# Token slots by 64 with paired groups, signals ahead of a gather, a later weight load and blocks closed without a drain

## What was changed

Places within an expert are split by 64 and not by 128: the block of 64 is found by rounding (multiply by 1/64, then add and subtract a large number), and `where` has six columns of pairs for the six blocks. `slot` has 64 columns a group, so that two groups fill one product's 128 columns: 12 products, each with 48 columns on the other side, of which the halves on the diagonal count. VectorE sums each half (`parts`) and adds low and high parts to the list. In the first routing the sum with a penalty, which is zero there, is left out and a signal takes its step. GpSimd gives 40 signals on a semaphore that nobody waits for, one after another, before it waits for the first token list. The first load of the second weights (`w2s`) waits for the third gathered tile, not for the first. Both blocks are closed without GpSimd's drain.

```diff
@@ -49,6 +49,7 @@
 QUAD = 32
 FOUND_AT = 64
 WARM_UP = 13
+FETCHED = 40
 HALVES = (slice(0, G // 2), slice(G // 2, G))
 NRAW = 10
 NW1 = 3
@@ -57,7 +58,7 @@
 EARLY_LOWS = 5
 MID_AFTER = (1, 3, 5)
 LATE_LOWS = 4
-STEPS = 68
+STEPS = 69
 START_STEPS = 7
 
 
@@ -321,7 +322,7 @@
             body((G - 2, 0), (G - 1, 1), None, None)
             body((G - 1, 1), None, None, None)
 
-        with nc.Block() as block:
+        with nc.Block(no_gpsimd_drain=True) as block:
             def chunk(x, b, c):
 
                 x = chunks(x)
@@ -1180,8 +1181,8 @@
     marks = sb("marks", [P, E], BF16)
     highest = sb("highest", [P, 1])
     level_rows = sb("level_rows", [QUAD, NTH])
-    slot = sb("slot", [P, G, P], BF16)
-    above = slot[:].rearrange("p g n -> p (g n)")[:, 0:G * NTH].rearrange("p (g n) -> p g n", n=NTH)
+    slot = sb("slot", [P, G, NTH], BF16)
+    above = slot[:]
     extremes = sb("extremes", [P, 3])
     edge = sb("edge", [P, 3, G])
     between = sb("between", [P, E, G], BF16)
@@ -1200,7 +1201,8 @@
     mine = sb("mine", [P, G], BF16)
     my_token = sb("my_token", [P, G, 2])
     pos = sb("pos", [P, 3, G])
-    where = sb("where", [P, G, TT, 2], BF16)
+    where = sb("where", [P, G, 2 * TT, 2], BF16)
+    parts = sb("parts", [NTH, 2, TT, 2])
     expert_id = sb("expert_id", [P, 1], U32)
     tok_next = sb("tok_next", [P, TT], U32)
     tok_s = sb("tok_s", [P, TT], U32)
@@ -1290,7 +1292,12 @@
         n, step, ask, answer = route_counts(dve, r)
         by_token = lambda x: x.rearrange("p e g -> p g e")
 
-        step(v.tensor_tensor(masked, scores, to_each_g(penalty[:]), ALU.add))
+        if alone:
+            masked = scores
+            dve.sem_inc(rt_step, 1)
+            n[0] += 1
+        else:
+            step(v.tensor_tensor(masked, scores, to_each_g(penalty[:]), ALU.add))
         step(v.tensor_reduce(best[:], by_token(masked), AX.X, ALU.max))
         if alone:
             yield
@@ -1417,18 +1424,17 @@
             yield n[1]
         answer()
         place = ps_r[:, 0:G]
-        v.tensor_scalar(pos[:, 0, :], place, float(P + 1), float(P), ALU.is_ge, ALU.mult)
-        step(v.tensor_scalar(pos[:, 1, :], place, float(2 * P + 1), float(P), ALU.is_ge, ALU.mult))
-        step(v.tensor_tensor(pos[:, 2, :], pos[:, 0, :], pos[:, 1, :], ALU.add))
-        v.scalar_tensor_tensor(pos[:, 0, :], place, -1.0, pos[:, 2, :], ALU.add, ALU.subtract)
-        for i in range(TT):
-            ins = v.scalar_tensor_tensor(where[:, :, i, :], pos[:, 2, :].unsqueeze(2).broadcast_to([P, G, 2]),
-                                         float(P * i), my_token[:], ALU.is_equal, ALU.mult)
+        step(v.tensor_scalar(pos[:, 0, :], place, 1.0 / NTH, -(NTH / 2 + 0.5) / NTH, ALU.mult, ALU.add))
+        step(v.tensor_scalar(pos[:, 1, :], pos[:, 0, :], ROUND, ROUND, ALU.add, ALU.subtract))
+        v.scalar_tensor_tensor(pos[:, 2, :], pos[:, 1, :], -float(NTH), place, ALU.mult, ALU.add)
+        for i in range(2 * TT):
+            ins = v.scalar_tensor_tensor(where[:, :, i, :], pos[:, 1, :].unsqueeze(2).broadcast_to([P, G, 2]),
+                                         float(i), my_token[:], ALU.is_equal, ALU.mult)
         step(ins)
         yield n[1]
         for gs in HALVES:
-            ins = v.tensor_tensor(slot[:, gs, :], iota[:].unsqueeze(1).broadcast_to([P, G // 2, P]),
-                                  pos[:, 0, gs].unsqueeze(2).broadcast_to([P, G // 2, P]), ALU.is_equal)
+            ins = v.tensor_tensor(slot[:, gs, :], iota[:, 1:NTH + 1].unsqueeze(1).broadcast_to([P, G // 2, NTH]),
+                                  pos[:, 2, gs].unsqueeze(2).broadcast_to([P, G // 2, NTH]), ALU.is_equal)
             if gs is HALVES[0]:
                 if alone:
                     ins.then_inc(half_asked, 1)
@@ -1437,9 +1443,13 @@
         yield n[1]
         answer()
         dve.wait_ge(s["idx_taken"], after("idx_taken", r, 1, back=1))
-        with nc.allow_low_precision(reason="whole numbers below 3072"):
-            v.tensor_reduce(tok_next[:], ps_r[:, 0:2 * TT].rearrange("p (c k) -> p c k", k=2), AX.X, ALU.add
-                            ).then_inc(s["idx_ready"], 1)
+        found = lambda b: ps_r[b * NTH:(b + 1) * NTH, b * 4 * TT:(b + 1) * 4 * TT].rearrange("p (c k) -> p c k", k=2)
+        for b in range(2):
+            ins = v.tensor_reduce(parts[:, b, :, :].rearrange("p t h -> p (t h)"), found(b), AX.X, ALU.add)
+        step(ins)
+        for h in range(2):
+            ins = v.tensor_tensor(tok_next[h * NTH:(h + 1) * NTH, :], parts[:, 0, :, h], parts[:, 1, :, h], ALU.add)
+        ins.then_inc(s["idx_ready"], 1)
         if alone:
             keep_given()
             keep_counts()
@@ -1497,11 +1507,12 @@
         nc.tensor.matmul(ps_r[:, 0:G], ones[:], before[:, 0, :], start=False, stop=True).then_inc(s["answered"], 1)
         yield
         first_half()
-        for g in range(G):
-            if alone and g == G // 2:
+        for j in range(G // 2):
+            if alone and j == G // 4:
                 asked()
-            mm = nc.tensor.matmul(ps_r[:, 0:2 * TT], slot[:, g, :], where[:, g, :, :].rearrange("p c k -> p (c k)"),
-                                  start=(g == 0), stop=(g == G - 1))
+            mm = nc.tensor.matmul(ps_r[:, 0:8 * TT], pairs[:, j, :],
+                                  where[:, 2 * j:2 * j + 2, :, :].rearrange("p b c k -> p (b c k)"),
+                                  start=(j == 0), stop=(j == G // 2 - 1))
         mm.then_inc(s["answered"], 1)
         yield
 
@@ -1518,7 +1529,7 @@
         sp.dma_start(w1s[:], rows_of(w1)).then_inc(m_sem["w1_gathered"], 16)
         sp.wait_ge(s["w2_low"], after("w2_low", r, FT1, back=1))
         if first:
-            sp.wait_ge(x_gathered[0], 16)
+            sp.wait_ge(x_gathered[TT - 1], 16)
         sp.dma_start(w2s[:, 0:2, :], rows_of(w2)[:, 0:2, :]).then_inc(m_sem["w2_gathered"], 16)
         sp.dma_start(w2s[:, 2:FT1, :], rows_of(w2)[:, 2:FT1, :]).then_inc(m_sem["w2_rest"], 16)
 
@@ -1644,7 +1655,8 @@
                 pool.sem_inc(pool_pass, 1)
                 piece_low(i, homes[i])
             pool.wait_ge(w_low, EARLY_LOWS)
-            pool.sem_inc(pool_pass, 1)
+            for _ in range(FETCHED):
+                pool.sem_inc(pool_pass, 1)
             gather_tokens(pool, 0)
             split_weights(0, MID_AFTER)
             for i in range(NPIECE - LATE_LOWS, NPIECE):
```

## The program it belongs to

```python
def _moe_ref(x, w_gate, w1, w2):
    logits = x @ w_gate                    # 3072 x 8
    order = np.argsort(-logits.flatten())
    for idx in order:
        tok, e = (int(idx) // E, int(idx) % E)
        if assigned[tok] >= 0 or counts[e] >= cap:   # cap = 384
            continue
        assigned[tok] = e
        counts[e] += 1
    for e in range(E):
        mask = assigned == e
        out[mask] = np.maximum(x[mask] @ w1[e], 0.0) @ w2[e]

def _moe2_ref(x, w_a, w_b, w_out):
    return ((x @ w_a) * (x @ w_b)) @ w_out
```

## Baseline

| what | value |
| --- | --- |
| median of 3 runs | 1169.05 us (1168.32 to 1172.24) |
| profiled execution, its own time | 1171.36 us |
| its span in the trace | 1169.6 us |
| granted TensorE clock, mean | 0.968 |
| TensorE busy | 1070.6 us (92%) |
| VectorE busy | 836.2 us (71%) |
| ScalarE busy | 515.9 us (44%) |
| GpSimd busy | 485.0 us (41%) |
| routing comparison, 768 elements (L1282) | 1104 ns mean, x80 |

### One profiled run, no edit

One profiled execution on the slowest core, in us unless ns is written; L12 is line 12 of the kernel. 1 busy time (PEld: TensorE's weight loads), 2 busy tenths in 40 slices (PEclk: granted clock), 3 DMA queues, 4 the chain that ended last, 5 costly groups with the idle time before them and its releaser, 6 DMA issues.

```text
span 1169.6 us, 36612 instructions
## 1 busy us (share of the span) xinstructions
PE 1070.6 (92%) x14221; PEld 982.5 (84%) x14221; DVE 836.2 (71%) x1741; ACT 515.9 (44%) x962; POOL 485.0 (41%) x480
## 2 busy tenths in 40 slices
PE   1799999999999943899999999999999999999996
PEld 1577777777777732899999999999999999999996
DVE  5789999999999857785775774775774874874221
ACT  6667777777777440322422423423323323323321
POOL 6566766666776432731512502402502502502400
PEclk9999999999999865999999999999999999999998
DMA  6233333444433352113012022021021030030000
GB/s 129 56 85 86 82 73 81 87 87 87 87 84 76 77 176 71 59 32 125 0 49 99 2 67 78 7 86 55 7 106 35 13 114 20 13 114 21 21 1 21
DMA packets 171922, 75.20 MB, mean 64 GB/s; under 512 B 148336, under 2 KB 166512, under 8 KB 171888
## 3 DMA queue, kind: packets, MB, share of 16 engines
q1 hardware_dynamic: 168816, 65.30, 21.5%
q0 software_dynamic: 3072, 9.44, 2.5%
HBM read 65.29 MB, written 9.44 MB: 64 GB/s over the span
## 4 chain that ended last, share of the span: by engine, by line
PE 57%; DVE 4%; issue 2%; DMA 0%; POOL 0%; ACT 0%; DVEq 0%; POOLq 0%; ACTq 0%
PE tb L1912 26%; PE acc L1559 7%; PE acc L1561 7%; PE acc L1560 7%; PE tb L1559 2%; PE tb L1561 2%; PE tb L1560 2%; DVE slot L1282 1%; PE ps_r L1473 1%; PE tb L1542 0%; PE tb L1865 0%; PE ps_r L1503 0%; PE tb L1866 0%; DVE thr L1274 0%; PE tb L1869 0%
## 5 line engine op out<-in xcount | busy, mean ns | idle before, releaser
L1738 ACT CAST ab_high<-ab 128x384 fp32r<-128x384 f32 x96 | 49.2, 513 | 232.6 <-DVE ab L1821 216.6
L1607 POOL TENSOR_TENSOR w_low<-w1s,w_high 128x384 fp32r<-128x384 f32 x64 | 65.6, 1034 | 151.6 <-ACT w_high L1683 151.5
L1821 DVE TENSOR_TENSOR ab<-tb,a_sb 128x384 f32<-128x384 f32 x96 | 53.3, 556 | 96.3 <-PE tb L1912 91.0
L1532 POOL DMA_INDIRECT xg<-x_rows,tok_next x24 | 23.4, 975 | 222.0 <-issue 192.7
L1912 PE MATMUL tb<-x_high,wb_high 128*128 128x384 f32 x288 | 99.6, 346 | 0.0
L1912 PE MATMUL tb<-x_high,wa_high 128*128 128x384 f32 x288 | 97.4, 338 | 0.0
L1559 PE MATMUL acc<-wo_high,ab_high 128*128 128x384 f32 x288 | 97.0, 337 | 0.4 <-DVE ab_low L1824 0.4
L1824 DVE TENSOR_TENSOR ab_low<-ab,ab_high 128x384 fp32r<-128x384 f32 x96 | 54.1, 564 | 60.1 <-ACT ab_high L1738 60.1
L1912 PE MATMUL tb<-x_high,wa_low 128*128 128x384 f32 x288 | 97.0, 337 | 0.0
L1561 PE MATMUL acc<-wo_high,ab_low 128*128 128x384 f32 x288 | 96.5, 335 | 0.0
L1560 PE MATMUL acc<-wo_low,ab_high 128*128 128x384 f32 x288 | 96.5, 335 | 0.0
(11 more groups left out here) (313 smaller groups left out, 3086.1 us busy)
## 6 DMA issues: line engine op xcount, KB each, us to landing
w1s<-in_moe_w SPq DMA_DIRECT2D x8, 1536.0 KB, 6.4
w2s<-in_moe_w SPq DMA_DIRECT2D x8, 1152.0 KB, 9.4
a_re_in<-in_a_re SPq DMA_DIRECT2D x32, 192.0 KB, 3.2
a_im_in<-in_a_im SPq DMA_DIRECT2D x32, 192.0 KB, 3.7
qk<-in_q SPq DMA_DIRECT2D x26, 192.0 KB, 2.7
qk<-in_k SPq DMA_DIRECT2D x26, 192.0 KB, 3.1
vv<-in_v SPq DMA_DIRECT2D x48, 96.0 KB, 2.8
x_rows<-ysb SPq DMA_DIRECT2D x24, 192.0 KB
```

Source lines behind the costliest of these rows:

```text
L1607: nc.gpsimd.tensor_tensor(w1p[1][:, f % NW1, :, :], w1_tile(f), w1p[0][:, f % NW1, :, :].bitcast(F32), ALU.subtract).then_inc(s["w1_low"], 1)
L1821: nc.vector.tensor_tensor(ab[:, f % 2, :], tb[(2 * f + 1) % 4][:, 0:CAP], a_sb[:, f % 2, :], ALU.mult).then_inc(s["ab_made"], 1)
```

## Expected

TensorE was taken to bound the eight rounds, one unoverlapped chain the time before them. 2.2 + 1.5 + 2.2 + 0.5 = 6.4 us if the fetch is hidden, 4.2 us if not, likeliest near 6: 1163.2 us, range 1160.3 to 1166.8.

## Measured

The edit saved 0.90% of the run time.

The changed kernel takes 1158.47 us (median of 6, 1156.99 to 1163.64) against 1169.11 us for six runs of before. The ratio is 0.9910 (95% interval 0.9887 to 0.9934), so 10.5 us less (7.7 to 13.2). The forecast was 1163.2 us, 5.9 us less. The profiled execution took 1158.38 us, its span is 1156.4 us, and the mean granted clock is 0.976. That of before had a span of 1169.6 us; it was itself 2.3 us above its median, so the 13.2 us between the two traces are more than the change is worth.

The account below looks back on a forecast made before the run.

Parts of the forecast that it names:

- GpSimd's drain at the end of the program: Closing of the second block, after the last scatter: leaving out GpSimd's drain was to give perhaps 0.5 us.
- The drain in the middle: Closing of the first block: GpSimd is done early there, so leaving out its drain was given no gain.
- The gap ahead of the first gather: First token list to first gather, 3.20 us: 40 signals may hide an instruction fetch, 2.2 us, 6 in 10, 1.3 us on average.
- The second weights last: Third gather: 1.2 us come back, but weights leave some 2.5 us later and ScalarE may wait as long; net nothing.
- The first routing: Chain before the first round: halved comparison 1.7 us less, with smaller gains and costs together 1.5 us.
- The rounds: Last routing products of a round, 12 for 24: some 0.31 us less each, in seven rounds 2.2 us.

## Looking back

### Why the prediction was wrong

**The direction was right, the size was not: 5.9 us were forecast and 10.5 us measured. The main cause of the gain is GpSimd's drain at the end of the program, 4.0 us, which I put at 0.5 us.** With this drain alone put back, the kernel took 1164.7 us, 4.4 us more by the ratios, and from the last scatter to the end of the span stood 6.94 us as before (6.93 us), against 2.94 us. Of them the drain itself, one instruction in the trace's records, takes 3.99 us, and it starts only when the last scatter has landed, so nothing hides it. The trace of before had it in plain sight: the last scatter starts at 1162.67 and lands 2.6 us later, at 1165.3, and the span ends at 1169.6. I never set the last row of work against the span, and put 0.5 us there without a row to take it from.

**The drain in the middle: nearly nothing by itself, as forecast, but not without effect.** With it put back, 0.49 us pass from GpSimd's last constant to ScalarE's first copy, 0.40 us without it. So the drain doesn't have one price: 0.1 us where GpSimd had sent no transfers of its own in the block, 4.0 us behind eight rounds of gathers and scatters. That these transfers make the difference was not tried. What the forecast had no term for is that this drain is also one instruction of GpSimd's program, and taking it out closes the gap of the next paragraph.

**The gap ahead of the first gather: 2.3 us, for the 2.2 us forecast, but the signals were not needed for it.** I had said that 40 signals in an idle wait might move a first fetch of instructions ahead, with 6 in 10. The gap is the time from the end of the first token list to the start of the first gather, and four cases were measured:

| | 40 signals | one signal |
| --- | --- | --- |
| first block closed without the drain | 1.08 us | 1.08 us |
| first block closed with the drain | 1.09 us | 4.15 us (before: 3.35 us) |

Either part alone closes the gap, so that the number came out right is in part luck. The cases differ in how many instructions GpSimd has ahead of the gather, 745 in the traces' records without the drain and 746 with it, and the gap went from 1.08 us to 4.15 us with that one more; 38 or 39 beyond, with 40 signals, it is short again. What fits all of them is that GpSimd gets its instructions in blocks, and that in the kernel before the edge of a block lay at the gather. The packets of the one instruction queue fit it: one of them falls into the gap where the gap is long; it comes 11 us ahead of the list where 40 signals stand before the wait, and behind the gather's start where only the drain is gone. The Trainium skill, "Runtime: NRT & Kernel Launch", section "Instruction fetch mechanics", says that an engine's instructions are refilled in blocks of 256 and that the cost of crossing an edge is mostly hidden. The placing by blocks agrees with these runs, though none shows a block's size; the hiding does not, if the reading is right, for then an edge right behind a long wait cost 2.3 to 3.1 us. The position of the edge itself was not read anywhere, nor which engine the packet is for; both are inferred from the packets, the counts and the four cases. Shown is that neither the drain nor the lack of signals makes the gap by itself, and that putting in the drain, one instruction of 0.05 us, can open 3.1 us of it; that the place of the gather in the program decides it and that a fetch fills it is argued.

**The second weights last: forecast as nothing net, worth 1.1 us.** The first half was right: with the weights still sent after the first tile (and the drain in the middle back) the third gather took 4.06 us and another 0.4 us went by up to the last product; with them last it took 3.06 us. The second half failed. I had taken it that ScalarE would wait for the late weights about as long as was won. They leave at 461.95, 0.1 us behind the third tile, and are there after 3.01 us, where the kernel before has 4.4 us at the least for this load, and ScalarE waits 1.08 us for them:

```profile
464.87 0.96 PE L1881 MATMUL tb<-x_low,w_high 128*128 128x384 f32 x3
464.98 0.93 ACT L1706 CAST w_high<-w2s 128x384 fp32r<-128x384 f32 x2 [1.08 <-DMA w2s<-in_moe_w]
...
465.86 0.49 ACT L1732 ACTIVATE hid_high<-tb 128x384 fp32r<-128x384 f32 x1
```

The first hidden layer's high parts still begin 4.0 us behind the turning of the third tile (461.86), as before (469.98 to 474.00), because the product they read ends only then. The row of the kernel before:

```profile
474.00 0.49 ACT L1720 ACTIVATE hid_high<-tb 128x384 fp32r<-128x384 f32 x1 [1.03 <-PE tb L1869]
```

The second layer's first product comes 5.79 us behind the turning in both. The wait fell into time in which ScalarE had nothing to do. It was close: the product ends at 465.83 and ScalarE's casts of the weights at 465.91, so there was no room for weights that come later still.

**The first routing: 1.4 us, for 1.5 us forecast.** With all of the routing put back it took 37.95 us for 36.53 us.

**The rounds: 1.1 us, for 2.2 us forecast.** The term was read rightly in one place, 0.30 us less for the last products of each of seven routings. What it left out is that the rest of a round became longer. The last round has no routing, and from its turning to its last product it takes 86.38 us in every kernel with slots by 64 and 86.08 us before; with slots by 128 put back it is 86.09 us (all from the turning of its first tile). The pitch of the others fell by 0.2 us and not by 0.3 us. Set against each other product by product, the last round loses its 0.3 us in the stretch of hidden layers (1068 to 1095 us), evenly, some 0.002 us on each of about 160 products. So the change of the slots and the routing causes it; by what way, no run tells.

**The rest.** The terms give 4.0 + 2.3 + 1.4 + 1.1 + 1.1 = 9.9 us of the 10.5 us, and the difference is well within the interval. A sum that leaves attention out, from VectorE's first sum behind it to the end of the span, shows each part in one number:

| kernel | us |
| --- | --- |
| before | 747.9 |
| changed | 738.0 |
| changed, the drain at the end back | 742.0 |
| changed, all routing as before | 740.6 |
| changed, one signal | 738.1 |
| changed, the signals at the start of the block | 738.1 |
| changed, the drain in the middle back and one signal | 741.3 |
| changed, the drain in the middle back, 40 signals, second weights after the first tile | 739.3 |

Each is the trace of one execution.

The 3.7 us by which attention ends earlier in one trace is no part of it: attention is the same code, and its last logits came between 416.8 and 421.5 us in the eight traces, 418.87 with one signal and 421.50 with the first drain back.

### What to carry to other kernels

Set the last row of work and its landing against the end of the span before costing anything else: what stands there with no work in it is on the path in full, and a closing drain can be most of it. A gap of 3 us that the profile calls issue, behind a long wait of an engine, may be an instruction fetch; look for an instruction packet in it, and know that an edit that adds or removes a single instruction ahead of it can open or close it. When two parts of a change might each do the same, try them apart, both with and without the other: here each alone closed the gap, and taking out one at a time from the changed kernel showed nothing. A transfer may be put behind a more urgent one at no cost where its reader has to wait for something else anyway; price it by that reader's next input, not by the transfer.

### What the hardware showed that I had not expected

- GpSimd's drain at a block's end took 4.0 us at the end of the program, beginning when its last transfer had landed, and 0.05 us after attention.
- One more instruction of GpSimd ahead of a gather (the drain; 746 recorded for 745) made the gap before the gather 4.15 us for 1.08 us, behind a wait of some 12 us; 38 more still closed it again. An instruction fetch in the gap is the likely reason, not a shown one.
- The third transfer of the first gather took 3.1 us alone, and 4.1 to 4.2 us with 1.5 MB of weights sent beside it.
